# Scores of two heads as two matmuls in separate row tiles and banks, in a chunked linear-attention and two-layer MLP kernel

## The chip, the cores and the metric

The kernel runs on one core of a Trainium2 chip. The metric is the device time of one execution in microseconds (us); lower is better.

## The reference

The reference computes a recurrent linear attention and, on its result, two feed-forward layers. Cut to what matters here:

```python
# r, k, v, w: (4 batches, 8 heads, 768 steps, 48); u: (8, 48)
for t in range(S):
    cur = einsum('bhd,bhe->bhde', u * k[t], v[t])
    y[t] = einsum('bhd,bhde->bhe', r[t], state + cur)
    state = w[t][:, :, :, None] * state + einsum('bhd,bhe->bhde', k[t], v[t])
x = y as (3072 tokens, 384)
h = x @ w_in;  x = (h * clip(h + 3, 0, 6) / 6) @ w_out        # 384 -> 2048 -> 384
xn = x / rms(x) * rms_g
out = (silu(xn @ w_gate) * (xn @ w_val)) @ w_out2             # 384 -> 1536 -> 384
```

## The kernel before, in words

**Attention by chunks.** The 768 steps are cut into 6 chunks of 128. In a chunk there are 16 units, each a pair of heads of one batch. The first head of a unit lies in partitions 0 to 47, the second in partitions 64 to 111, and 48 to 63 are padding, so most operations of a unit work on 112 partitions (`DP`). For a unit, VectorE makes the running product of the decays `cum` (L530), its reciprocal (L538) and the scaled keys `ki` (L545). The decayed queries `rd` (L285) come from VectorE in the early stages and from GpSimd later. ScalarE makes `kd` from `ki` (L387).

**The scores** of both heads come from one fp32 matmul (L862): `ki` is the stationary operand, 112 rows by 128 columns, and `rdb` the moving one, 112 by 256. `rdb` is a block form of `rd`: head 0's queries in its rows and the first 128 columns, head 1's in its rows and the last 128, zeros elsewhere. The zeros are written once (L691), and ScalarE copies the queries in, two copies per unit (L382, in `rdb_copy`). An fp32 matmul runs as two passes, each with its own weight load; so the trace counts two MATMUL and two LDWEIGHTS for each. After the scores TensorE transposes `kd` (L869, one pass).

VectorE multiplies the scores by the causal mask (`mask_scores`, L551, into `att`), and ScalarE copies the transposed keys to `kdT` (`kdT_copy`, L392). Later TensorE does the unit's outputs (`outputs`): queries by the state (L883), the new state term `kdT` by `v` (L888), and `att` by `v` for each head (L892, four passes for the two heads). VectorE then updates the state, one instruction per head (`update_state`, L559).

**Banks.** For units after the first 8 of the run (`turns` is 1) the scores have bank 5 (`ps_s`), and the transposed keys and the state term have bank 6 (`ps_t`). The first 8 units take turns between two sets (`turns` is 2), with the transposed keys in another bank again (`ps_h`).

**The MLP beside it.** The first MLP layer runs in passes of 16 steps. A step `f` makes one slice of 128 hidden features (`up`, nine matmuls, L806 to L808), passes it through ScalarE (L407), VectorE (`hidden`, L590), ScalarE (L415) and GpSimd (L721), and multiplies the slice made two steps before into the output (`down`, nine matmuls, L822). Attention runs one chunk ahead of it, one unit per step. The order of the work on every engine is written out by hand in each engine's `run1`. On TensorE a step of the steady stage is: up(f), outputs of unit f-1, down(f-2), at each fourth unit a transpose of the attention result (L901), scores of unit f. In the last step of a pass the scores stand right behind the outputs, ahead of the down product (`soon`).

**The stages**, by the time in the profile, in us: to 44, the first 8 units with no MLP beside them; to 100, units 8 to 15, one in two steps of 256 tokens; to 161, chunk 1 beside 16 steps of 256 tokens; to 525, chunks 2 to 5 beside steps of 512 tokens, 16 units in each 91 us; from there to 1049.8 no attention: the last pass of the first layer and the whole second layer.

The waits for results of other engines stand in `scores` and `outputs` of the tensor block, `mask_scores` and `update_state` of the vector block, and `kdT_copy` of the scalar block. Every engine takes its instructions in program order.

Of the kernel before, what the change touches and what calls it, by code (L numbers as in the profile page):

```python
# [34 lines left out]
P = 128  # L35
# [24 lines left out]
def build(nc, wrkT, vrkN, u, w_in, w_out, w_gate, w_val, w_out2, rms_g, out, x2_dram):  # L60
    with ExitStack() as ctx:
# [29 lines left out]
        rd = sa("rd", [P, URING, C])  # L91
        rdb = sa("rdb", [P, 2, 2, C])
        ki = sa("ki", [P, 2, C])
# [18 lines left out]

        bank = [ctx.enter_context(nc.psum_tensor(f"bank{i}", [P, 512], F32)) for i in range(8)]
        ps_h = bank[0:2]
        ps_o = bank[2:5]
        ps_s, ps_t, ps_y = bank[5:8]
        ps_v = bank[5:7]

        def attn_banks(c, i):


            if isinstance(c, int) and c == 0 and i < HU:
                return (ps_s, ps_o[0])[i % 2], (ps_t, ps_o[1])[i % 2], ps_h[i % 2], 2
            return ps_s, ps_t, ps_t, 1

        def yT_bank(c, b):

            return ps_o[2] if isinstance(c, int) and c == 0 and b < HU // PAIRS else ps_y

# [11 lines left out]
        s_id = sem("s_id")  # L141
        NCONST = 8
        s_cum, s_inv, s_rd, s_rdb, s_ki = (sem(n) for n in ("s_cum", "s_inv", "s_rd", "s_rdb", "s_ki"))
        s_kd, s_kdT = sem("s_kd"), sem("s_kdT")
# [221 lines left out]
        def _(act):  # L366
# [9 lines left out]

            def rdb_copy(n, i):

                act.wait_ge(s_rd, n + 1)
                for j in range(2):  # L380
                    rows = slice(HI2 * j, HI2 * j + D)
                    act.activation(rdb[rows, i % 2, j, :], rd[rows, i % URING, :], ACT.Copy).then_inc(s_rdb, 1)  # L382

            def kd_mul(n, i):
# [5 lines left out]
            def kdT_copy(c, i):  # L390
                act.wait_ge(p_kt, unit(c, i) + 1)
                act.activation(kdT[:, i % 2, :], attn_banks(c, i)[1][:, 0:DP], ACT.Copy).then_inc(s_kdT, 1)  # L392

# [46 lines left out]
            def run1(e, ca, par_a, steps, pieces, norm=None, **ends):  # L440
                run = Run(steps, **ends)
                for s, (f, i, o) in enumerate(steps):
                    todo = list(range(*pieces[s]))
                    if i is not None and i == run.first and not run.begun:
                        rdb_copy(unit(ca, i), i)
                        kd_mul(unit(ca, i), i)
# [5 lines left out]
                    if nxt:  # L452
                        rdb_copy(unit(*nxt), nxt[1])
# [67 lines left out]
        def _(dve):  # L521
# [26 lines left out]
            def mask_scores(c, i):  # L548

                dve.wait_ge(p_sc, unit(c, i) + 1)  # L550
                dve.tensor_tensor(att[:, i % 2, :, :], attn_banks(c, i)[0][:, 0:2 * C].rearrange("p (j t) -> p j t", j=2),  # L551
                                  mask[:, :].unsqueeze(1).broadcast_to([P, 2, C]), ALU.mult).then_inc(s_mask, 1)

            def update_state(c, i):

                dve.wait_ge(p_st, unit(c, i) + 1)
                for j in range(2):
                    rows, cols = slice(HI2 * j, HI2 * j + D), slice(j * D, (j + 1) * D)
                    dve.scalar_tensor_tensor(out=state[rows, i, cols], in0=state[rows, i, cols],  # L559
                                             scalar=cum[rows, i % URING, C:C + 1],  # L560
                                             in1=attn_banks(c, i)[2][rows, P + j * D:P + (j + 1) * D],
                                             op0=ALU.mult, op1=ALU.add).then_inc(s_state, 1)
# [237 lines left out]
        def _(pe):  # L800
# [54 lines left out]
            def scores(c, i):  # L855

                n, q = unit(c, i), i % 2
                bank_s, bank_k, bank_sum, turns = attn_banks(c, i)
# [12 lines left out]
            def outputs(c, i):  # L871
# [4 lines left out]
                if pair == 0:  # L876
# [3 lines left out]
                    else:  # L880
# [3 lines left out]
                          skip_group_check=True)  # L884
                bank_k, bank_sum, turns = attn_banks(c, i)[1:]
                if bank_k is not bank_sum:
                    need(pe, s_state, 2 * (n - turns + 1))
# [138 lines left out]
```

## Time and profile before

| what | us |
|---|---|
| median of 3 runs | 1052.88 |
| lowest and highest run | 1051.67, 1052.96 |
| profiled execution, first to last instruction (span) | 1049.8 |
| TensorE matmul busy in it | 1016.2 |
| VectorE, ScalarE, GpSimd busy | 607.0, 409.7, 300.3 |

The profile is of one execution. The page gives no time for it but the span, so 1049.8 us is that execution's own time from its first to its last instruction, and what lies around the span (the start and end of the program) is about 3.1 us when the median is set against it. In the timeline a row merges neighbouring instructions of the same line: 0.59 x2 means that two instructions took 0.59 us from the start of the first to the end of the last. Ends of matmuls are modelled, and matmuls overlap; the distance from start to start is what one takes from the engine.

### The profile page before, as it was taken

Reading aid. Unit: us, or ns where it says so; the run is one execution under the profiler, and the core shown is the slowest. Engines: PE = TensorE matmul, PEld = TensorE weight load, DVE = VectorE, ACT = ScalarE, POOL = GpSimd, SP = SyncE. Lnnn points to the kernel's source line nnn. Section 1 sums busy time; section 2 is a strip of 40 time slices with the busy share of each in tenths; the row PEclk is TensorE's granted clock in tenths of the full one; section 3 lists DMA queues with packets and bytes.
Section 4 is the critical chain, followed back from the end, with each engine's and each line's share of the span. In section 5 each row is a group of like instructions: output and inputs, shape, how many; then the busy total and the mean of one; then the engine's idle time right before and its main releaser. Section 6 shows DMA issues by size and latency. Waiting matters only on the chain.

```text
span 1049.8 us, 14975 instructions
## 1 busy us (share of the span) xinstructions
PE 1016.2 (97%) x5100; PEld 851.1 (81%) x5100; DVE 607.0 (58%) x1121; ACT 409.7 (39%) x901; POOL 300.3 (29%) x323
## 2 busy tenths in 40 slices
PE   4889999999999999999999899999999999999998
PEld 4779998888888888888887688888888888888887
DVE  7777887666665766666458646336336345345332
ACT  4455555444443544544354522322322322312222
POOL 5574544443433434344343300100101001001000
PEclk9999999999999999999999999999999999999999
DMA  8542332212211311220042300100100000000000
GB/s 210 144 122 83 74 85 77 68 46 76 67 45 45 95 47 45 75 67 22 0 147 79 127 17 1 61 0 12 48 0 30 30 0 30 30 0 0 31 1 30
DMA packets 30674, 56.87 MB, mean 54 GB/s; under 512 B 2736, under 2 KB 21168, under 8 KB 30640
## 3 DMA queue, kind: packets, MB, share of 16 engines
q1 hardware_dynamic: 20848, 43.06, 14.5%
q10 hardware_dynamic: 9792, 13.37, 4.4%
q8 instruction: 19, 0.31, 0.1%
q14 instruction: 15, 0.12, 0.0%
HBM read 46.60 MB, written 9.83 MB: 54 GB/s over the span
## 4 chain that ended last, share of the span: by engine, by line
PE 81%; DVE 9%; issue 4%; ACT 3%; POOL 2%; DMA 1%; ACTq 0%; DVEq 0%; POOLq 0%; SPq 0%
PE bank L822 29%; PE bank L806 14%; PE bank L808 14%; PE bank L807 14%; PE bank L862 3%; PE bank L892 3%; DVE ki L538 2%; PE bank L883 2%; PE bank L888 1%; DVE act_g L590 1%; DVE cum L530 1%; PE bank L901 1%; DVE w_dn L597 1%; PE bank L869 1%; POOL gs L721 1%
## 5 line engine op out<-in xcount | busy, mean ns | idle before, releaser
L822 PE MATMUL bank<-gs,w_dn 128*128 128x512 f32 (+1 forms) x1656 | 383.6, 377 | 0.4 <-POOL gs L721 0.4
L822 PEld LDWEIGHTS bank<-gs,w_dn 128*128 128x128 f32 x1656 | 289.4, 189 | 52.4 <-POOL gs L721 1.2
L806 PE MATMUL bank<-xs,w_up 128*128 (+2 forms) x603 | 236.0, 391 | 3.4 <-DVE act_g L590 3.4
L808 PE MATMUL bank<-xs,w_up 128*128 (+2 forms) x603 | 226.5, 376 | 0.0
L807 PE MATMUL bank<-xs,w_up 128*128 (+2 forms) x603 | 225.8, 374 | 0.0
L721 POOL TENSOR_TENSOR gs<-act_g,gs 128x512 fp32r<-128x512 f32 (+1 forms) x112 | 128.8, 1150 | 264.0 <-ACT gs L415 263.8
L672 DVE TENSOR_TENSOR act_u<-act_u,bank 128x512 f32<-128x512 f32 x72 | 49.5, 688 | 153.9 <-ACT act_u L481 153.9
L806 PEld LDWEIGHTS bank<-xs,w_up 128*128 128x128 f32 x603 | 114.1, 189 | 28.6 <-DVE act_g L590 4.3
L808 PEld LDWEIGHTS bank<-xs,w_up 128*128 128x128 f32 x603 | 113.9, 189 | 21.1
L807 PEld LDWEIGHTS bank<-xs,w_up 128*128 128x128 f32 x603 | 114.3, 189 | 19.4 <-issue 1.4
L407 ACT ACTIVATE act_u<-bank,half 128x512 f32<-128x512 f32 (+1 forms) x112 | 69.8, 623 | 124.9 <-PE bank L808 118.9
L485 ACT ACTIVATE gs<-act_g 128x512 fp32r<-128x512 f32 x72 | 45.5, 632 | 155.8 <-DVE act_g L678 155.8
L590 DVE SCALAR_TENSOR_TENSOR act_g<-act_u,bank 128x512 f32<-128x512 f32 (+1 forms) x112 | 68.2, 609 | 55.0 <-ACT act_u L407 54.5
L481 ACT ACTIVATE act_u<-bank 128x512 f32<-128x512 f32 x72 | 42.9, 595 | 142.3 <-PE bank L808 142.3
L538 DVE RECIPROCAL ki<-cum 112x128 f32<-112x128 f32 x96 | 90.6, 944 | 0.4
L754 POOL TENSOR_TENSOR xs<-ntmp,xs 128x1536 f32 (+1 forms) x6 | 21.6, 3592 | 236.2 <-ACT xs L437 236.2
L415 ACT ACTIVATE gs<-act_g 128x512 fp32r<-128x512 f32 (+1 forms) x112 | 62.8, 561 | 43.6 <-DVE act_g L590 43.4
L678 DVE TENSOR_TENSOR act_g<-act_u,bank 128x512 f32<-128x512 f32 x72 | 49.6, 688 | 51.8 <-PE bank L808 51.7
L862 PE MATMUL bank<-rdb,ki 112*128 112x256 f32 x192 | 63.5, 413 | 14.9 <-DVE ki L545 14.9
L682 DVE TENSOR_TENSOR gs<-act_g,gs 128x512 fp32r<-128x512 f32 x72 | 52.6, 730 | 36.9 <-ACT gs L485 36.3
L382 ACT ACTIVATE rdb<-rd 48x128 f32<-48x128 f32 x192 | 58.4, 304 | 31.5 <-DVE rd L285 14.8
L551 DVE TENSOR_TENSOR att<-bank,mask 128x256 f32<-128x256 f32 x96 | 39.9, 416 | 46.4 <-PE bank L862 45.9
(75 smaller groups left out, 1233.5 us busy)
## 6 DMA issues: line engine op xcount, KB each, us to landing
inT<-in_wrkT SPq DMA_DIRECT2D x48, 288.0 KB, 4.7
inN<-in_vrkN SPq DMA_DIRECT2D x24, 576.0 KB, 4.2
raw<-in_w_out ACTq DMA_DIRECT2D x28, 192.0 KB, 2.4
x_dram<-xo SPq DMA_DIRECT2D x6, 768.0 KB, 3.3
x<-x_dram SPq DMA_DIRECT2D x6, 768.0 KB, 4.4
out<-xo SPq DMA_DIRECT2D x5, 768.0 KB, 3.3
raw<-in_w_in ACTq DMA_DIRECT2D x16, 192.0 KB, 3.4
raw<-in_w_gate ACTq DMA_DIRECT2D x12, 192.0 KB, 2.5
```

What stands on the lines that cost most here:

```text
L382: act.activation(rdb[rows, i % 2, j, :], rd[rows, i % URING, :], ACT.Copy).then_inc(s_rdb, 1)
L407: act.activation(act_u[:, f % 2, tok], ps_h[f % 2][:, tok], ACT.Relu, scale=1.0 / 6.0, bias=half[:, 0:1]).then_inc(s_u, 1)
L415: act.activation(gs[:, f % GRING, 0, tok], act_g[:, f % 2, tok], ACT.Copy).then_inc(s_ghi, 1)
L538: dve.reciprocal(ki[0:DP, i % 2, :], cum[0:DP, i % URING, 1:C + 1]).then_inc(s_inv, 1)
L590: dve.scalar_tensor_tensor(out=act_g[:, f % 2, tok], in0=act_u[:, f % 2, tok], scalar=1.0, in1=ps_h[f % 2][:, tok], op0=ALU.min, op1=ALU.m ...
L682: dve.tensor_tensor(gs[:, f % GRING, 1, :], act_g[:, f % 2, :], gs[:, f % GRING, 0, :].bitcast(F32), ALU.subtract).then_inc(s_hlo, 1)
L721: pool.tensor_tensor(gs[:, f % GRING, 1, tok], act_g[:, f % 2, tok], gs[:, f % GRING, 0, tok].bitcast(F32), ALU.subtract).then_inc(s_glo, 1)
L806: pe.matmul(dst, w_hi, x_hi, start=first, stop=False)
L807: pe.matmul(dst, w_hi, x_lo, start=False, stop=False)
L808: last = pe.matmul(dst, w_lo, x_hi, start=False, stop=end)
L822: last = pe.matmul(ps_o[m][:, tok], w[:, wp, m * P:(m + 1) * P], gs[:, f % GRING, xp, tok], start=f == 0 and a == 0, stop=f == nf - 1 and ...
L862: pe.matmul(bank_s[:, 0:2 * C], ki[0:DP, q, :], rdb[0:DP, q, :, :].rearrange("p j t -> p (j t)"), start=True, stop=True).then_inc(p_sc, 1)
```

## The change

- The tile `rdb`, its memset, its semaphore and ScalarE's two copies per unit are gone.
- `scores` makes two fp32 matmuls. For head j it takes rows 64j to 64j+47 of `ki` as the stationary and of `rd` as the moving operand (48 rows, 128 columns), and writes to bank j of a pair of banks. Each is two passes, so the unit has four passes of 128 moving columns where it had two of 256.
- A pair of banks is allocated as one tensor. After the first 8 units: bank 5 holds the scores of head 0 and the transposed keys (columns 256 on), bank 6 the scores of head 1 and the state term (columns 128 on). The first 8 units use two such pairs in turn, and for them the transposed keys stay in a bank of their own.
- So waits move. `scores` now waits for the state update and the `kdT` copy of the unit before (two before in the first 8) ahead of its first matmul; it waited for the mask there, and for the state only ahead of the transpose. With shared banks `mask_scores` waits for the transpose too, and `kdT_copy` for the mask.
- In `outputs` the state-term matmul comes behind the wait for the mask; it stood ahead of it.

```diff
-        rdb = sa("rdb", [P, 2, 2, C])
...
         def attn_banks(c, i):
             if isinstance(c, int) and c == 0 and i < HU:
-                return (ps_s, ps_o[0])[i % 2], (ps_t, ps_o[1])[i % 2], ps_h[i % 2], 2
-            return ps_s, ps_t, ps_t, 1
+                return (ps_st, ps_o01)[i % 2], ps_h[i % 2], 2
+            return ps_st, ps_st[:, 0, :], 1
+
+        KCOL = 2 * P
+
+        def keys_apart(c, i):
+            return attn_banks(c, i)[2] == 2
...
-            def rdb_copy(n, i):
-
-                act.wait_ge(s_rd, n + 1)
-                for j in range(2):
-                    rows = slice(HI2 * j, HI2 * j + D)
-                    act.activation(rdb[rows, i % 2, j, :], rd[rows, i % URING, :], ACT.Copy).then_inc(s_rdb, 1)
-
...
                 act.wait_ge(p_kt, unit(c, i) + 1)
-                act.activation(kdT[:, i % 2, :], attn_banks(c, i)[1][:, 0:DP], ACT.Copy).then_inc(s_kdT, 1)
+                if not keys_apart(c, i):
+                    act.wait_ge(s_mask, unit(c, i) + 1)
+                act.activation(kdT[:, i % 2, :], attn_banks(c, i)[1][:, KCOL:KCOL + DP], ACT.Copy).then_inc(s_kdT, 1)
...
                 dve.wait_ge(p_sc, unit(c, i) + 1)
-                dve.tensor_tensor(att[:, i % 2, :, :], attn_banks(c, i)[0][:, 0:2 * C].rearrange("p (j t) -> p j t", j=2),
+                if not keys_apart(c, i):
+                    dve.wait_ge(p_kt, unit(c, i) + 1)
+                dve.tensor_tensor(att[:, i % 2, :, :], attn_banks(c, i)[0][:, :, 0:C],
                                   mask[:, :].unsqueeze(1).broadcast_to([P, 2, C]), ALU.mult).then_inc(s_mask, 1)
...
-            dve.memset(rdb[:, :, :, :], 0.0).then_inc(const, 1)
...
                 pe.wait_ge(s_ki, n + 1)
-                need(pe, s_mask, n - turns + 1)
-                pe.wait_ge(s_rdb, 2 * (n + 1))
-                pe.matmul(bank_s[:, 0:2 * C], ki[0:DP, q, :], rdb[0:DP, q, :, :].rearrange("p j t -> p (j t)"),
-                          start=True, stop=True).then_inc(p_sc, 1)
+                pe.wait_ge(s_rd, n + 1)
+                need(pe, s_kdT, n - turns + 1)
+                need(pe, s_state, 2 * (n - turns + 1))
+                for j in range(2):
+                    rows = slice(HI2 * j, HI2 * j + D)
+                    last = pe.matmul(bank_s[:, j, 0:C], ki[rows, q, :], rd[rows, i % URING, :], start=True, stop=True)
+                last.then_inc(p_sc, 1)
                 pe.wait_ge(s_kd, n + 1)
-                if bank_k is bank_sum:
-                    need(pe, s_state, 2 * n)
-                else:
-                    need(pe, s_kdT, n - turns + 1)
-                pe.transpose(bank_k[:, 0:DP], kd[0:DP, q, :], ident[0:DP, 0:DP]).then_inc(p_kt, 1)
+                pe.transpose(bank_k[:, KCOL:KCOL + DP], kd[0:DP, q, :], ident[0:DP, 0:DP]).then_inc(p_kt, 1)
...
-                pe.matmul(bank_sum[0:DP, P:P + W2], kdT[:, q, :], v[:, cols], start=True, stop=True).then_inc(p_st, 1)
                 pe.wait_ge(s_mask, n + 1)
+                pe.matmul(attn_banks(c, i)[0][0:DP, 1, P:P + W2], kdT[:, q, :], v[:, cols], start=True, stop=True).then_inc(p_st, 1)
```

## Rows read from the trace of the kernel before

**Rows 1.** The page, part 1: busy time, share of the span, instructions.

```profile
PE 1016.2 (97%) x5100; PEld 851.1 (81%) x5100; DVE 607.0 (58%) x1121; ACT 409.7 (39%) x901; POOL 300.3 (29%) x323
```

**Rows 2.** Busy time by stretch: stretch, its length, each engine, granted clock, DMA share, GB/s.

```profile
100.00:161.00 61.00, 58.58 (x469) 54.87 (x468) 50.12 (x119) 33.59 (x98) 29.48 (x43) 1.00 0.31 78
...
252.00:343.00 91.00, 90.72 (x478) 75.96 (x477) 57.62 (x125) 41.69 (x104) 38.05 (x44) 1.00 0.22 62
```

**Rows 3.** Timeline of one unit in the steady stage: start, length, engine, line.

```profile
303.61 0.59 PE L862 MATMUL bank<-rdb,ki 112*128 112x256 f32 x2
...
304.04 0.26 PE L869 MATMUL bank<-ident,kd 112*128 112x112 f32 x1
...
304.24 0.42 DVE L551 TENSOR_TENSOR att<-bank,mask 128x256 f32<-128x256 f32 x1 [1.04 <-PE bank L862]
...
304.33 0.26 ACT L392 ACTIVATE kdT<-bank 128x112 f32<-128x112 f32 x1 [1.31 <-PE bank L869]
...
306.21 0.36 PE L883 MATMUL bank<-state,rd 112*128 112x96 f32 x2
```

**Rows 4.** Timeline of one unit's outputs in the steady stage.

```profile
300.66 0.36 PE L883 MATMUL bank<-state,rd 112*128 112x96 f32 x2
...
300.97 0.53 PEld L892 LDWEIGHTS bank<-inN,att 128*128 128x128 f32 x4
...
301.42 0.77 PEld L822 LDWEIGHTS bank<-gs,w_dn 128*128 128x128 f32 x4
```

**Rows 5.** Line 862, the whole run: count, shortest, median and longest in ns.

```profile
L862 PE MATMUL bank<-rdb,ki x192: 377/379/796, 10.7 to 517.4; 112*128 112x256 f32 x192
```

**Rows 6.** Timeline of the stage with one unit in two steps.

```profile
58.34 0.63 ACT L382 ACTIVATE rdb<-rd 48x128 f32<-48x128 f32 x2
...
59.75 0.40 ACT L387 ACTIVATE kd<-ki,cum 112x128 f32<-112x128 f32 x1 [0.78 <-DVE ki L545]
...
61.24 0.46 PE L883 MATMUL bank<-state,rd 112*128 112x96 f32 x2 [0.62 <-ACT kdT L392]
```

**Rows 7.** Timeline around the second unit of the first 512-token pass.

```profile
166.90 0.66 PE L862 MATMUL bank<-rdb,ki 112*128 112x256 f32 x2
...
167.15 0.55 DVE L559 SCALAR_TENSOR_TENSOR state<-state,cum,bank 48x48 f32<-48x48 f32 x2
...
167.85 0.29 PE L869 MATMUL bank<-ident,kd 112*128 112x112 f32 x1 [0.29 <-DVE state L559]
```

**Rows 8.** Timeline around the last unit of that pass.

```profile
244.03 0.56 DVE L559 SCALAR_TENSOR_TENSOR state<-state,cum,bank 48x48 f32<-48x48 f32 x2 [2.16 <-PE bank L888]
...
244.23 0.66 PE L862 MATMUL bank<-rdb,ki 112*128 112x256 f32 x2
...
244.73 0.28 PE L869 MATMUL bank<-ident,kd 112*128 112x112 f32 x1
```

**Rows 9.** Line 869, the whole run: idle before it, us and times.

```profile
  issue: 7.1, 15
```

**Rows 10.** Timeline of two units beside steps of 256 tokens.

```profile
131.45 0.27 ACT L392 ACTIVATE kdT<-bank 128x112 f32<-128x112 f32 x1
...
132.25 0.40 DVE L551 TENSOR_TENSOR att<-bank,mask 128x256 f32<-128x256 f32 x1
...
132.34 0.36 PE L883 MATMUL bank<-state,rd 112*128 112x96 f32 x2
...
134.09 0.55 DVE L559 SCALAR_TENSOR_TENSOR state<-state,cum,bank 48x48 f32<-48x48 f32 x2
...
134.32 0.60 PE L862 MATMUL bank<-rdb,ki 112*128 112x256 f32 x2
```

**Rows 11.** Timeline in the first stage.

```profile
30.54 0.55 DVE L559 SCALAR_TENSOR_TENSOR state<-state,cum,bank 48x48 f32<-48x48 f32 x2
...
30.67 1.22 PE L862 MATMUL bank<-rdb,ki 112*128 112x256 f32 x2 [0.72 <-DVE ki L545]
...
33.12 0.39 DVE L551 TENSOR_TENSOR att<-bank,mask 128x256 f32<-128x256 f32 x1
```

More of the change, by code:

```diff
@@ L111, in build @@
         nt = sb("nt", [P, TT])
[L113 to L117, printed above, removed]
+        ps_h = [ctx.enter_context(nc.psum_tensor(f"bank{i}", [P, 512], F32)) for i in range(2)]
+        ps_o01 = ctx.enter_context(nc.psum_tensor("bank23", [P, 2, 512], F32))
+        ps_o2 = ctx.enter_context(nc.psum_tensor("bank4", [P, 512], F32))
+        ps_st = ctx.enter_context(nc.psum_tensor("bank56", [P, 2, 512], F32))
+        ps_y = ctx.enter_context(nc.psum_tensor("bank7", [P, 512], F32))
+        ps_o = [ps_o01[:, 0, :], ps_o01[:, 1, :], ps_o2]
+        ps_v = [ps_st[:, 0, :], ps_st[:, 1, :]]
         def attn_banks(c, i):
             if isinstance(c, int) and c == 0 and i < HU:
-                return (ps_s, ps_o[0])[i % 2], (ps_t, ps_o[1])[i % 2], ps_h[i % 2], 2
-            return ps_s, ps_t, ps_t, 1
+                return (ps_st, ps_o01)[i % 2], ps_h[i % 2], 2
[3 more added lines that the diff above has]
+            return attn_banks(c, i)[2] == 2
         def yT_bank(c, b):
-            return ps_o[2] if isinstance(c, int) and c == 0 and b < HU // PAIRS else ps_y
+            return ps_o2 if isinstance(c, int) and c == 0 and b < HU // PAIRS else ps_y
         ldT = [sem(f"ldT{i}") for i in range(2)]
@@ L141, in build @@
         s_id = sem("s_id")
-        NCONST = 8
-        s_cum, s_inv, s_rd, s_rdb, s_ki = (sem(n) for n in ("s_cum", "s_inv", "s_rd", "s_rdb", "s_ki"))
+        NCONST = 7
+        s_cum, s_inv, s_rd, s_ki = (sem(n) for n in ("s_cum", "s_inv", "s_rd", "s_ki"))
         s_kd, s_kdT = sem("s_kd"), sem("s_kdT")
@@ L444, in run1 @@
                     if i is not None and i == run.first and not run.begun:
-                        rdb_copy(unit(ca, i), i)
                         kd_mul(unit(ca, i), i)
@@ L452, in run1 @@
                     if nxt:
-                        rdb_copy(unit(*nxt), nxt[1])
                         if f is None and todo:
@@ L560, in update_state @@
                                              scalar=cum[rows, i % URING, C:C + 1],
-                                             in1=attn_banks(c, i)[2][rows, P + j * D:P + (j + 1) * D],
+                                             in1=attn_banks(c, i)[0][rows, 1, P + j * D:P + (j + 1) * D],
                                              op0=ALU.mult, op1=ALU.add).then_inc(s_state, 1)
@@ L857, in scores @@
                 n, q = unit(c, i), i % 2
-                bank_s, bank_k, bank_sum, turns = attn_banks(c, i)
+                bank_s, bank_k, turns = attn_banks(c, i)
                 pe.wait_ge(s_ki, n + 1)
-                need(pe, s_mask, n - turns + 1)
-                pe.wait_ge(s_rdb, 2 * (n + 1))
-                pe.matmul(bank_s[:, 0:2 * C], ki[0:DP, q, :], rdb[0:DP, q, :, :].rearrange("p j t -> p (j t)"),
-                          start=True, stop=True).then_inc(p_sc, 1)
-                pe.wait_ge(s_kd, n + 1)
-                if bank_k is bank_sum:
-                    need(pe, s_state, 2 * n)
-                else:
-                    need(pe, s_kdT, n - turns + 1)
-                pe.transpose(bank_k[:, 0:DP], kd[0:DP, q, :], ident[0:DP, 0:DP]).then_inc(p_kt, 1)
+                pe.wait_ge(s_rd, n + 1)
[5 more added lines that the diff above has]
+                last.then_inc(p_sc, 1)
+                pe.wait_ge(s_kd, n + 1)
+                pe.transpose(bank_k[:, KCOL:KCOL + DP], kd[0:DP, q, :], ident[0:DP, 0:DP]).then_inc(p_kt, 1)
             def outputs(c, i):
@@ L884, in outputs @@
                           skip_group_check=True)
-                bank_k, bank_sum, turns = attn_banks(c, i)[1:]
-                if bank_k is not bank_sum:
-                    need(pe, s_state, 2 * (n - turns + 1))
-                pe.matmul(bank_sum[0:DP, P:P + W2], kdT[:, q, :], v[:, cols], start=True, stop=True).then_inc(p_st, 1)
                 pe.wait_ge(s_mask, n + 1)
+                pe.matmul(attn_banks(c, i)[0][0:DP, 1, P:P + W2], kdT[:, q, :], v[:, cols], start=True, stop=True).then_inc(p_st, 1)
                 for j in range(2):
```

## The prediction

> **What bounds the kernel now.** I read the busy times first. TensorE is busy with matmuls for 1016.2 of 1049.8 us [rows 1]. The stretches then say where that is a bound. In a steady pass of 91 us (16 units) TensorE is busy 90.72 us and VectorE 57.62; in the 61 us of chunk 1, which runs beside steps of 256 tokens, TensorE is busy 58.58 and VectorE 50.12 [rows 2]. So in the steady stage each nanosecond that a unit takes from TensorE is a nanosecond of the end, ScalarE has half its time free, and only in the first 44 us and in part of the next 56 do other engines set the pace. The change touches nothing behind 525 us, where the attention has ended.
>
> Next, one unit closely. The two passes of the scores start at 303.61 and the transpose of the keys at 304.04: the scores take 0.43 us of TensorE, 0.217 a pass [rows 3]. Where the moving operand is short, the weight load is what a pass costs: the four loads of the output passes begin at 300.97 and the next line's load at 301.42, 0.112 us each, though these passes have 48 columns [rows 4].
>
> **Part 1: the four passes of the scores.** Streaming 128 fp32 columns takes half of 0.217, 0.108 us, and loading 128 columns of weights 0.112. One behind the other, four passes take 4 x 0.112 = 0.45 us for 0.43: +0.01 us a unit. The trace has no matmul of 64 rows or fewer, so two things about it are unknown.
>
> *Overlap.* The heads stand in different rows and write to different banks, so passes of different heads might run together. In program order (head 0 twice, head 1 twice) only the two in the middle are neighbours. The bounds are 0 and two whole passes, 0.22 us; I take one pass, 0.11, for those neighbours.
>
> *Changing the shape of the array*, once before the scores and once behind them. Lower bound 0. Upper bound: the engine empties and then loads its weights uncovered. A pass of the scores lasts 379 ns [rows 5] but occupies 217, so 0.16 us of it is depth. An uncovered load shows at a restart: the two passes of L883 take 0.46 us after an idle stretch [rows 6] and 0.36 in the steady stage [rows 4], so 0.10. Together 0.26 a change, 0.52 a unit. I take 0.10 a change, the uncovered load alone: the restart is the nearest row to a load that can't be prefetched, and that the depth is paid too no row suggests. That is 0.20 a unit.
>
> Sum: 0.01 - 0.11 + 0.20 = **+0.10 us a unit**, between -0.21 and +0.53. It counts in full for the 64 units beside 512-token steps and the 16 of chunk 1, and for half of it in the 8 units of the stage before, where TensorE waits for ScalarE's copy (0.62 us, [rows 6]): 84 units, **+8.4 us**.
>
> The Trainium skill, TensorEngine Tiling, section Tiling Modes (Key Properties), says that changing the tiling mode drains the engine, which speaks against this change. No row of this trace shows a change of mode. By it the sum would be nearer to the upper bound.
>
> **Part 2: ScalarE's copies go.** Two copies, 0.63 us a unit, leave ScalarE [rows 6]. Next in its queue is `kd`, which waits for `ki` (0.78 us in [rows 6]); the queries are always made before `ki`. What becomes free is waiting time for `kd`: **0**. The memset and its count in the constants' semaphore cost nothing that can be seen either. On TensorE the wait for the copies becomes one for `rd`, which comes earlier.
>
> **Part 3: the state wait ahead of the scores.** Before, TensorE could make the scores while VectorE still updated the state of the unit before; only the transpose waited. In the second unit of a pass the scores start at 166.90, the state is done at 167.15 + 0.55 = 167.70 and the transpose starts at 167.85 [rows 7]. With the wait in front, the scores start at about 167.73 and the transpose 0.43 later, at 168.16: +0.31 us. In the last unit of the pass the scores start at 244.23, the state ends at 244.59 and the transpose starts at 244.73 [rows 8]; with the wait in front it starts at about 244.61 + 0.43 = 245.04: +0.31 again. The other 14 units of a steady pass have the state 0.9 to 1.2 us before the scores. These late states are the idle time before the transposes, 15 times in the run [rows 9]. So 2 units x 4 passes x 0.31 = **+2.5 us**.
>
> In chunk 1 there are 9 late states. One: the scores start at 134.32 and the state ends at 134.09 + 0.55 = 134.64 [rows 10]; seven cost 0.31 and two, where the state is only 0.20 late, 0.22: 2.6 us. Behind the waiting scores stand the transpose and the next up product, and behind those every other engine; so this is not recovered.
>
> In the first 8 units the wait is for the state two units back. There the state update starts at 30.54 and lasts 0.55, and the scores started at 30.67 [rows 11]: they move by 0.4 us. Who waits for them is the mask at 33.12 [rows 11], 1.2 us behind their end, so: 0.
>
> **Part 4: mask behind the transpose, keys' copy behind the mask.** In the steady stage the transpose ends at 304.30 and the mask started at 304.24; it moves by 0.1 to 304.33, ends at 304.75, and the copy (0.26) ends at 305.03, for a use at 306.21 [rows 3]: 0. Beside 256-token steps there is only half as long, and at the first unit of a group of four VectorE is late with the mask: the keys' copy ran at 131.45, the mask until 132.65, and L883 started at 132.34 [rows 10]. Then the copy ends at 132.93 and L883 starts at 132.95, 0.6 late, in 3 units: 1.8 us. Since TensorE is then 0.6 behind, the following unit's state wait (0.31, three of the 9 above) vanishes: net 0.9. With part 3, chunk 1 gets 2.6 + 0.9 = **+3.5 us**. The state term behind the mask wait costs 0, because the copy that it needs has already waited for the mask.
>
> **Sum.** 8.4 + 2.5 + 3.5 = 14.4 us. The durations come from the profiled execution, span 1049.8 us; the median, 1052.88, holds 3.1 us more around it, which the change doesn't touch. 1052.9 + 14.4 = **1067.3 us**. A measurement of this kernel can tell about 0.2%, 2.1 us, from no change.
>
> **Rivals.** *A, the heads run together* (ends faster): the row tiles work side by side and changing shape is free. For it: disjoint rows and banks, one semaphore only on the last matmul. Against it: passes are issued in order, and loads have a pace of 0.112 us however short the pass is [rows 4]. At the full overlap a unit costs 0.21 us less: 84 x -0.21 = -17.6, with 6.0 of waits -11.6: 1041 us. It decides below -6.0/84 = -0.07 us a unit; with one pass overlapped and free changes (-0.10) the time is 1050.5. The same page, section Tiling Modes, says that different tiles can load weights and multiply in parallel; no row here shows it.
>
> *B, the array empties at each change*: +0.53 us a unit, 84 x 0.53 = 44.5, with the waits 50.5: 1103 us. For it: the depth of 0.16 us is real, and a partial sum under way can't change its path. Against it: no row shows that depth paid.
>
> *C, nothing overlaps and nothing is paid*: the split does not do what it says, the passes go one behind the other at the load's pace: 84 x 0.01 + 6.0 = 6.8: 1059.7 us. TensorE's rows in this trace behave like that everywhere.
>
> **Chances.** Forecast (+0.05 to +0.2 a unit) 0.30; C (around 0) 0.20; B and what lies between it and the forecast 0.15; A, half or whole, 0.27; and 0.08 for a small overlap that just pays for the 6 us of waits. So faster 0.27, same 0.08, slower 0.65. The range takes in C, the half overlap and most of A on one side (down to 1044, -0.18 a unit) and changes of 0.2 us each on the other (0.30 a unit, 25 + 6 us, and a margin for more waits: 1092). Within the slower cases alone it would be 1057 to 1092.
>
> **What would show it.** In the profile of the changed kernel: L862's line with four MATMUL and four LDWEIGHTS a unit; from the first score pass to the transpose 0.43 us where C holds, 0.5 to 0.6 by the forecast (the gap at the entry or at the exit), 0.9 or more by B, 0.35 or less by A. Next, idle time before the scores released by the state update, twice in each steady pass, and none before the transpose. Three waits of 0.6 us before L883 for the keys' copy in chunk 1. A steady pass of 91 us should take 0.6 + 16 x 0.10 = 2.2 us more. ScalarE should lose its 192 copies, some 60 us of busy time, with no effect. I am wrong in sign if the four passes take under 0.36 us with the changes, and wrong in the mechanism if the steady pass grows by waits that I put at 0, such as the mask or the copy.

## The result and the profile after

The changed kernel takes **1069.4 us** (median of 4 runs, 1069.2 to 1071.2) against 1052.9 us for the kernel before, measured beside it. The ratio is 1.0161, with a 95% interval of 1.0149 to 1.0174: slower by 16.5 us. The prediction was 1067.3 us. Run once more later, it gave 1071.8 us and a ratio of 1.0173 (1.0159 to 1.0187); so two medians of one kernel can lie 2.4 us apart. One execution of the kernel before, at a mean granted clock of 0.72, took 1797 us and is left out. What lies around the span is 1.7 to 1.8 us in each execution that has both times; the 3.1 us given ahead of the prediction set the median against the span of a shorter execution.

From the page of the changed kernel, part 1 and two groups of part 5 (part 1 is to be read against [rows 1]):

```profile
PE 1027.8 (96%) x5292; PEld 843.8 (79%) x5292; DVE 599.2 (56%) x1120; ACT 360.8 (34%) x709; POOL 300.9 (28%) x323
...
L867 PE MATMUL bank<-rd,ki 48*128 48x128 f32 x384 | 50.0, 338 | 22.2 <-DVE ki L546 11.7
...
L395 ACT ACTIVATE kdT<-bank 128x112 f32<-128x112 f32 x96 | 25.1, 261 | 131.4 <-DVE att L554 130.7
```

and the scores' group from the page of the kernel before:

```profile
L862 PE MATMUL bank<-rdb,ki 112*128 112x256 f32 x192 | 63.5, 413 | 14.9 <-DVE ki L545 14.9
```

ScalarE lost its 192 copies and 49 us of busy time. TensorE has 192 passes more, as forecast (384 for 192 on the scores' line). But the union of the scores' passes is *smaller*, 50.0 us for 63.5: they overlap. And the copy of the transposed keys now waits for the mask, 130.7 us in all.

This is the timeline of unit 57, the one of [rows 3], in the changed kernel:

```profile
314.64 0.30 PEld L867 LDWEIGHTS bank<-rd,ki 48*128 48x128 f32 x4 [0.35 <-issue]
314.64 0.49 PE L867 MATMUL bank<-rd,ki 48*128 48x128 f32 x4
315.06 0.14 PEld L870 LDWEIGHTS bank<-ident,kd 112*128 112x128 f32 x1
315.06 0.32 PE L870 MATMUL bank<-ident,kd 112*128 112x112 f32 x1
...
315.15 0.48 PE L808 MATMUL bank<-xs,w_up 128*128 x1
...
315.49 0.42 DVE L554 TENSOR_TENSOR att<-bank,mask 128x256 f32<-128x256 f32 x1 [1.34 <-PE bank L870]
```

From the first score pass to the transpose (called the score slot below) it is 0.42 us, where it was 0.43. What is new stands around it. The weight load of the scores, which ran ahead under the matmul before it, now begins with its own matmul, after 0.35 us in which TensorE loaded nothing. The transpose too begins together with its load, and it takes 0.32 us where it took 0.26.

The late state of the first unit of a pass, second unit's scores, one steady pass after the one of [rows 7]:

```profile
267.50 0.55 DVE L562 SCALAR_TENSOR_TENSOR state<-state,cum,bank 48x48 f32<-48x48 f32 x2
...
268.10 0.49 PE L867 MATMUL bank<-rd,ki 48*128 48x128 f32 x4 [0.51 <-DVE state L562]
...
268.52 0.32 PE L870 MATMUL bank<-ident,kd 112*128 112x112 f32 x1
```

The scores start 0.05 us behind the end of the state, and nothing waits before the transpose any more. That is the moved wait, as foreseen. The transpose starts 0.47 us behind the state (268.52 against 268.05); in the kernel before it was 0.15 [rows 7].

Stage lengths, from the start of the scores of one unit to that of another, in the profiled executions (units are numbered over the run; 32, 48, 64 and 80 begin the steady passes; the last column runs from the last unit's scores to the end of the span):

| kernel | to 8 | 8-16 | 16-32 | 32-48 | 48-64 | 64-80 | 80-95 | to the end | span |
|---|---|---|---|---|---|---|---|---|---|
| before | 41.6 | 55.6 | 65.8 | 91.3 | 90.9 | 91.0 | 80.8 | 532.7 | 1049.8 |
| changed | 42.1 | 57.2 | 70.4 | 94.2 | 93.7 | 93.7 | 83.6 | 532.9 | 1067.8 |

So 11.1 us of the 18.0 between the spans come from the four steady passes, 4.6 from chunk 1, and 2.1 from what is before it. Of these 2.1, 1.5 come with a stretch at half clock that only the changed kernel's execution has (see The clock).

### The profile page after: what moved, and what is told of

The parts are those of the page before. It is cut to its first block, busy times and chain, and to the rows that moved or that the text cites. A ratio compares the mean times of both kernels' runs of the same rounds, so it can differ in the third digit from the quotient of the medians.

```text
span 1067.8 us, 15278 instructions
## 1 busy us (share of the span) xinstructions
PE 1027.8 (96%) x5292; PEld 843.8 (79%) x5292; DVE 599.2 (56%) x1120; ACT 360.8 (34%) x709; POOL 300.9 (28%) x323
## 3 DMA queue, kind: packets, MB, share of 16 engines
q1 hardware_dynamic: 20848, 43.06, 14.4%
## 4 chain that ended last, share of the span: by engine, by line
PE 84%; DVE 9%; issue 3%; ACT 2%; DMA 1%; POOL 0%; ACTq 0%; DVEq 0%; POOLq 0%; SPq 0%
PE bank L824 29%; PE bank L808 14%; PE bank L810 14%; PE bank L809 13%; PE bank L867 3%; PE bank L890 3%; PE bank L884 2%; DVE ki L539 2%; PE bank L870 2%; PE bank L887 2%; DVE cum L531 1%; DVE act_g L593 1%; PE bank L899 1%; DVE w_dn L600 1%; DMA inT<-in_wrkT 1%
## 5 line engine op out<-in xcount | busy, mean ns | idle before, releaser
L808 PEld LDWEIGHTS bank<-xs,w_up 128*128 128x128 f32 x603 | 118.9, 197 | 23.7 <-DVE act_g L593 4.5
L810 PEld LDWEIGHTS bank<-xs,w_up 128*128 128x128 f32 x603 | 114.0, 189 | 21.3
L809 PEld LDWEIGHTS bank<-xs,w_up 128*128 128x128 f32 x603 | 114.4, 190 | 19.5 <-issue 1.4
L593 DVE SCALAR_TENSOR_TENSOR act_g<-act_u,bank 128x512 f32<-128x512 f32 (+1 forms) x112 | 68.2, 609 | 57.5 <-ACT act_u L410 56.7
L418 ACT ACTIVATE gs<-act_g 128x512 fp32r<-128x512 f32 (+1 forms) x112 | 63.9, 571 | 73.3 <-DVE act_g L593 73.2
L867 PE MATMUL bank<-rd,ki 48*128 48x128 f32 x384 | 50.0, 338 | 22.2 <-DVE ki L546 11.7
L395 ACT ACTIVATE kdT<-bank 128x112 f32<-128x112 f32 x96 | 25.1, 261 | 131.4 <-DVE att L554 130.7
```

The lines of the kernel that those rows point to most:

```text
L418: act.activation(gs[:, f % GRING, 0, tok], act_g[:, f % 2, tok], ACT.Copy).then_inc(s_ghi, 1)
L593: dve.scalar_tensor_tensor(out=act_g[:, f % 2, tok], in0=act_u[:, f % 2, tok], scalar=1.0, in1=ps_h[f % 2][:, tok], op0=ALU.min, op1=ALU.m ...
L808: pe.matmul(dst, w_hi, x_hi, start=first, stop=False)
L809: pe.matmul(dst, w_hi, x_lo, start=False, stop=False)
L810: last = pe.matmul(dst, w_lo, x_hi, start=False, stop=end)
L867: last = pe.matmul(bank_s[:, j, 0:C], ki[rows, q, :], rd[rows, i % URING, :], start=True, stop=True)
```

## The experiments

Ten kernels were run, each against the kernel before on the same chip. Their stages, in the same form. The last column is the time at half the granted clock in the stages 8-16 and 16-32 of the profiled execution; the changed kernel has 3.4, 0 there and the kernel before 0, 0. No steady pass of any kernel has any, so the columns from 32 on compare without it.

| kernel | median us | to 8 | 8-16 | 16-32 | 32-48 | 48-64 | 64-80 | 80-95 | to the end | half clock |
|---|---|---|---|---|---|---|---|---|---|---|
| waits_only | 1064.3 | 42.2 | 56.1 | 71.3 | 92.6 | 92.4 | 92.4 | 82.3 | 533.4 | 0, 3.4 |
| two_padded | 1064.0 | 42.7 | 59.1 | 70.1 | 92.8 | 92.5 | 92.5 | 82.3 | 533.1 | 6.8, 0 |
| same_rows | 1087.0 | 43.8 | 58.5 | 74.5 | 97.2 | 96.8 | 96.8 | 86.4 | 532.9 | 3.4, 3.4 |
| four_changes | 1116.0 | 43.5 | 61.1 | 78.3 | 102.8 | 102.5 | 102.5 | 91.8 | 533.4 | 6.8, 3.4 |
| state_first | 1062.1 | 41.7 | 56.9 | 70.2 | 92.5 | 92.2 | 92.2 | 82.1 | 532.7 | 3.4, 3.4 |
| mask_chain | 1057.9 | 41.8 | 56.2 | 69.0 | 92.0 | 91.6 | 91.4 | 81.5 | 532.7 | 0, 0 |
| copies_kept | 1071.9 | 42.0 | 61.3 | 70.6 | 94.2 | 93.8 | 93.8 | 83.6 | 532.7 | 13.6, 0 |
| one_head | 1069.1 | 42.5 | 57.7 | 70.2 | 94.1 | 93.6 | 93.7 | 83.5 | 532.7 | 6.8, 0 |
| wait_between | 1070.4 | 41.6 | 57.5 | 70.2 | 94.2 | 93.7 | 93.7 | 83.3 | 533.0 | 3.4, 0 |
| changed_again | 1071.8 | 42.3 | 57.5 | 73.3 | 94.2 | 93.7 | 93.7 | 83.6 | 532.7 | 3.4, 6.8 |

### The array: same_rows, four_changes, one_head

**same_rows** keeps the two changes of shape and takes the overlap away: both matmuls read the first head's 48 rows, and the second head's scores are not computed.

```diff
-                    rows = slice(HI2 * j, HI2 * j + D)
-                    last = pe.matmul(bank_s[:, j, 0:C], ki[rows, q, :], rd[rows, i % URING, :], start=True, stop=True)
+                    last = pe.matmul(bank_s[:, j, 0:C], ki[0:D, q, :], rd[0:D, i % URING, :], start=True, stop=True)
```

> The changed kernel, but both score matmuls read the first head's 48 rows, so the second head's scores are not computed. The shape still changes twice a unit, but both matmuls stand in one row tile. Theory 1: no overlap, four passes one behind the other, from the first pass to the transpose 0.63 to 0.65 us for 0.42, 84 units x 0.21 = 18 us more: 1085 to 1090. Rival (the records only look parallel, the overlap brings nothing): within 3 us of the changed kernel, 1069.

Measured: 1087.0 us, ratio 1.0328 (1.0310 to 1.0347). One unit of its timeline (TensorE):

```profile
338.13 0.71 PE L866 MATMUL bank<-rd,ki 48*128 48x128 f32 x4
338.77 0.32 PE L869 MATMUL bank<-ident,kd 112*128 112x112 f32 x1
```

0.64 us for the slot that took 0.42, and the median steady unit takes 5.93 us for 5.72: the overlap is worth 0.21 us a unit. In all it is 17.6 us over the changed kernel's first median, 15.2 over its second, and 11.9 in the four steady passes. The rival falls.

**four_changes** puts the transpose between the heads.

```diff
-                for j in range(2):
-                    rows = slice(HI2 * j, HI2 * j + D)
-                    last = pe.matmul(bank_s[:, j, 0:C], ki[rows, q, :], rd[rows, i % URING, :], start=True, stop=True)
-                last.then_inc(p_sc, 1)
+                pe.matmul(bank_s[:, 0, 0:C], ki[0:D, q, :], rd[0:D, i % URING, :], start=True, stop=True)
                 pe.wait_ge(s_kd, n + 1)
                 pe.transpose(bank_k[:, KCOL:KCOL + DP], kd[0:DP, q, :], ident[0:DP, 0:DP]).then_inc(p_kt, 1)
+                rows = slice(HI2, HI2 + D)
+                pe.matmul(bank_s[:, 1, 0:C], ki[rows, q, :], rd[rows, i % URING, :], start=True, stop=True).then_inc(p_sc, 1)
```

> The changed kernel with the transpose of the keys put between the two heads' score matmuls: four changes of shape a unit and no overlap. Theory 1: two more changes at 0.18 us and 0.21 us of lost overlap, 0.57 us a unit, 84 x 0.57 = 48 us over the changed kernel: 1110 to 1125. Rival (what stands before the scores is a wait for other engines and not the change of shape): as same_rows, about 1088.

Measured: 1116.0 us, ratio 1.0602 (1.0583 to 1.0621), 46.6 us over the changed kernel for 48 expected. TensorE in one unit:

```profile
340.82 0.39 PE L824 MATMUL bank<-gs,w_dn 128*128 128x512 f32 x1
341.14 0.49 PE L865 MATMUL bank<-rd,ki 48*128 48x128 f32 x2
341.55 0.32 PE L867 MATMUL bank<-ident,kd 112*128 112x112 f32 x1
341.80 0.48 PE L869 MATMUL bank<-rd,ki 48*128 48x128 f32 x2
342.21 0.50 PE L808 MATMUL bank<-xs,w_up 128*128 x1
```

The two passes of one head take 0.41 us here from their start to the next line's, nearly as much as the four of both heads in the changed kernel (0.42). The transpose takes 0.25 where it occupied about 0.11 in the kernel before (an estimate: 0.34 from the transpose to the second pass of the next up product, less 0.23 for the first one). The price comes with the change between the 48-row matmuls and the full-height work around them, and it is paid each time. It isn't the waits in front of the scores: waits_only has the same ones (for the copies in place of `rd`) and no gap.

**one_head** leaves the second head's matmul out (its scores are not computed).

> The changed kernel without the second head's score matmul; its scores are not computed, and the mask reads the first head's twice. Theory 1 (the second head runs wholly beside the first): the same distance from the first score pass to the transpose, 0.42 us, and the same time as the changed kernel, 1069. Rival (the overlap is partial): 0.05 to 0.1 us a unit less, 1061 to 1065.

Measured: 1069.1 us, ratio 1.0159 (1.0145 to 1.0173). The same time as with both heads, and a score slot of 0.416 us for 0.422 in the median steady unit. The second head is free. The rival falls.

### One matmul or two, in the old shape: waits_only, two_padded

**waits_only** goes back to one matmul of 112 rows from the padded copies, and keeps the new banks of keys and state and all moved waits. The scores' part of its edit (the copies, their semaphore and the mask's view of the scores follow it):

```diff
...
-                for j in range(2):
-                    rows = slice(HI2 * j, HI2 * j + D)
-                    last = pe.matmul(bank_s[:, j, 0:C], ki[rows, q, :], rd[rows, i % URING, :], start=True, stop=True)
-                last.then_inc(p_sc, 1)
+                pe.matmul(bank_s[:, 0, 0:2 * C], ki[0:DP, q, :], rdb[0:DP, q, :, :].rearrange("p j t -> p (j t)"),
+                          start=True, stop=True).then_inc(p_sc, 1)
```

> The changed kernel with the scores made again by one matmul of 112 rows from the zero-padded copies; its bank layout and all of its moved waits stay. Theory 1 (the two changes of the array's shape cost 0.18 us each, the overlap of the heads gives 0.21 back, net +0.15 us a unit; the waits are small): about 3 us over the kernel before, 1054 to 1058. Rival (the moved waits carry most of the loss): 1064 or more.

Measured: 1064.3 us, ratio 1.0113 (1.0095 to 1.0131). **My theory lost here**: the waits cost 11.4 us by themselves, not 3, and the rival's number came true. The array's part is still there, since the median unit in waits_only takes as long as before (within 0.01 us) and in the changed kernel 0.14 us longer; but the two don't add up (below). Nor is this the price of the same waits in the changed kernel. Its late state, the one shown above:

```profile
266.04 0.55 DVE L572 SCALAR_TENSOR_TENSOR state<-state,cum,bank 48x48 f32<-48x48 f32 x2
...
266.74 0.67 PE L876 MATMUL bank<-rdb,ki 112*128 112x256 f32 x2 [0.68 <-ACT rdb L391]
...
267.25 0.26 PE L879 MATMUL bank<-ident,kd 112*128 112x112 f32 x1
```

The scores start 0.15 us behind the state and the slot is 0.51, so the transpose comes 0.65 behind the state; in the changed kernel it is 0.05, 0.42 and 0.47. (The releaser named is not the one that counts: that copy is for the next unit.)

**two_padded** makes two matmuls of the old shape.

```diff
                 for j in range(2):
-                    rows = slice(HI2 * j, HI2 * j + D)
-                    last = pe.matmul(bank_s[:, j, 0:C], ki[rows, q, :], rd[rows, i % URING, :], start=True, stop=True)
+                    last = pe.matmul(bank_s[:, j, 0:C], ki[0:DP, q, :], rdb[0:DP, q, j, :], start=True, stop=True)
                 last.then_inc(p_sc, 1)
```

> As waits_only, but the scores are two matmuls of 112 rows and 128 columns each from the zero-padded copies, to the two banks: twice the passes, no 48-row tile, so no change of shape and no overlap. Theory 1: from the first score pass to the transpose 0.45 us for 0.43, so 1 to 2 us over waits_only, 1055 to 1060. Rival (twice the passes and the second bank are what costs): as slow as the changed kernel, 1069.

Measured: 1064.0 us, ratio 1.0107 (1.0089 to 1.0125), the same as waits_only.

```profile
309.06 0.61 PE L877 MATMUL bank<-rdb,ki 112*128 112x128 f32 x4
309.51 0.26 PE L880 MATMUL bank<-ident,kd 112*128 112x112 f32 x1
```

Four passes of 128 columns take 0.444 us in the median unit for 0.433, +0.01 as worked out, and its steady passes are within 0.15 us of those of waits_only. Neither the number of passes nor the second bank is what costs.

### The waits one by one: state_first, mask_chain

Both start from the kernel before and only add waits.

```diff
                 need(pe, s_mask, n - turns + 1)
+                need(pe, s_kdT, n - turns + 1)
+                need(pe, s_state, 2 * (n - turns + 1))
```

> The kernel before, with one thing added: the scores also wait for the state update and the keys' copy of the unit before. Theory 1 (two waits moved, each with a price of its own): about 6 us over the kernel before, of which 0.9 to 1.0 in each of the four steady passes, 1057 to 1060. By the prediction's working it would be 5 us, 1058. Rival (this wait alone is nearly the whole loss of waits_only): 1062 or more.

Measured: 1062.1 us, ratio 1.0084 (1.0069 to 1.0098). A steady pass takes 1.1 to 1.3 us more; I had 0.6 in the prediction and 0.9 to 1.0 here. Each of the two late states of a pass costs 0.6 us, and no other unit changes. Here the scores start 0.24 us behind the state and the transpose 0.77.

```diff
+                if attn_banks(c, i)[3] == 1:
+                    act.wait_ge(s_mask, unit(c, i) + 1)
...
+                if attn_banks(c, i)[3] == 1:
+                    dve.wait_ge(p_kt, unit(c, i) + 1)
...
+                pe.wait_ge(s_mask, n + 1)
                 pe.matmul(bank_sum[0:DP, P:P + W2], kdT[:, q, :], v[:, cols], start=True, stop=True).then_inc(p_st, 1)
-                pe.wait_ge(s_mask, n + 1)
```

> The kernel before, with these waits added: the mask waits for the transpose, the keys' copy for the mask, the state term for the mask. Theory 1: about 4 us over the kernel before, 0.6 in each steady pass at the first unit of each group of four, and 1.8 or more in chunk 1: 1055 to 1059. By the prediction's working it would be 2 us, 1055. Rival (these waits cost nothing alone): 1053.

Measured: 1057.9 us, ratio 1.0055 (1.0041 to 1.0069). A steady pass takes 0.4 to 0.7 us more, which the prediction had at nothing: 0.3 us at unit 4 of the pass, 0.13 at units 8 and 12, the units in which the mask is late. Unit 56, one of them, in mask_chain:

```profile
304.65 0.40 DVE L555 TENSOR_TENSOR att<-bank,mask 128x256 f32<-128x256 f32 x1
...
305.15 0.27 ACT L394 ACTIVATE kdT<-bank 128x112 f32<-128x112 f32 x1 [1.48 <-DVE att L555]
...
305.52 0.30 PEld L887 LDWEIGHTS bank<-state,rd 112*128 112x128 f32 x2 [0.31 <-issue]
305.56 0.43 PE L887 MATMUL bank<-state,rd 112*128 112x96 f32 x2
```

The copy ends at 305.42. Where nothing is late, the weight load of this line starts 0.23 us ahead of its matmul (310.98 and 311.21 in the unit behind this one). The last up pass starts at 305.26 and takes 0.23, so the matmul's old start would be 305.49, 0.07 behind the copy's end. Yet it starts 0.07 late, since the load follows the copy by 0.11; and the load is uncovered, so the two passes take 0.43 us in place of 0.36. So the slack counts to the start of the load, and not to that of the matmul.

The two parts bring 9.2 and 5.1 us, together 14.3, where waits_only has 11.4. The medians mix in the clock; in the steady passes it is 4.8 and 2.4 us, together 7.2, for 5.8. That the shorter wait is partly free behind the longer one is not what these show: the mask's units cost the same in both kernels (2.3 us in the four passes), and the late states cost 4.8 us in state_first and 3.6 in waits_only. The wait for ScalarE's copies stands behind the wait for the state in state_first and ahead of it in waits_only; whether that is the reason was not tried.

### The copies and the order of the passes: copies_kept, wait_between

**copies_kept** is the changed kernel in which ScalarE still makes the copies, which nothing reads; the two score matmuls are written on two lines.

> The changed kernel, in which ScalarE still makes the two copies of the queries per unit, which nothing reads; the two score matmuls stand on lines of their own. Theory 1: with the keys' copy held back by the mask ScalarE is late at the start of a pass, so leaving out its copies is worth 0.26 us a pass and 1 to 2 us in all: 1070 to 1072. Rival (the prediction's: the copies are worth nothing): 1069.4. The lines show whether the second matmul's first pass starts before the first matmul's second.

Measured: 1071.9 us, ratio 1.0182 (1.0168 to 1.0196). In the steady passes the copies cost 0.1 us a pass or less, against my 0.26, and 0.2 us in chunk 1; the difference stands in units 8 to 15, 61.3 us for 57.2. There the granted clock shows longer stretches at half speed in the profiled execution, 13.6 us for 3.4 (stretch, its length, TensorE busy, granted clock, DMA share, GB/s):

```profile
56.00:58.00 2.00, 2.00 (x11) 0.50 0.58 186
...
80.00:82.00 2.00, 2.00 (x11) 0.50 0.34 103
82.00:84.00 2.00, 2.00 (x12) 0.50 0.38 101
```

By the price of 1.5 us for 3.4 (below), the 10.2 us more at half clock would make 4.5 us, and the stage is 4.1 longer: the clock alone can account for it. Nor do the medians show a worth of the copies: 1071.9 with them, 1069.4 and 1071.8 without. The two lines answer the other question:

```profile
318.82 0.37 PE L875 MATMUL bank<-rd,ki 48*128 48x128 f32 x1
318.82 0.37 PE L877 MATMUL bank<-rd,ki 48*128 48x128 f32 x1
319.03 0.27 PE L875 MATMUL bank<-rd,ki 48*128 48x128 f32 x1
319.04 0.27 PE L877 MATMUL bank<-rd,ki 48*128 48x128 f32 x1
319.24 0.32 PE L880 MATMUL bank<-ident,kd 112*128 112x112 f32 x1
```

The passes alternate: the second matmul (L877) makes its first pass beside the first matmul's first. Both passes of both heads overlap, so all of the overlap's 0.21 us is there.

**wait_between** moves the wait for the state to between the two matmuls.

```diff
                 need(pe, s_kdT, n - turns + 1)
+                pe.matmul(bank_s[:, 0, 0:C], ki[0:D, q, :], rd[0:D, i % URING, :], start=True, stop=True)
                 need(pe, s_state, 2 * (n - turns + 1))
-                for j in range(2):
-                    rows = slice(HI2 * j, HI2 * j + D)
-                    last = pe.matmul(bank_s[:, j, 0:C], ki[rows, q, :], rd[rows, i % URING, :], start=True, stop=True)
+                second = slice(HI2, HI2 + D)
+                last = pe.matmul(bank_s[:, 1, 0:C], ki[second, q, :], rd[second, i % URING, :], start=True, stop=True)
```

> The changed kernel with the wait for the state update moved from ahead of the first head's score matmul to between the two. Theory 1 (a wait that is already met costs nothing and the passes still alternate; where the state is late the first head goes ahead): 0 to 2 us less than the changed kernel, 1067 to 1069, score slot 0.42 us in the median unit. Rival (a wait between them keeps the engine from alternating the passes of the two matmuls, so the overlap goes): as same_rows, slot 0.64 us, about 1087.

> The changed kernel once more, as the reference for wait_between on the same chip: 1069 us. Half-clock stretches of 3.4 us behind idle stretches of TensorE in the first 120 us come and go between executions of one kernel; each costs up to 1.7 us, so single executions should spread over some 2 us.

Measured: 1070.4 us, ratio 1.0174 (1.0160 to 1.0187), against 1071.8 and 1.0173 for the changed kernel beside it. The median slot is 0.422 us and the passes still alternate, so a wait that is met doesn't keep them apart. The steady passes are as long as in the changed kernel: letting the first head go ahead gains nothing, since the transpose still comes 0.47 us behind the late state. At those states the first head's passes run alone, up to 0.52 us ahead of the state.

### The clock

The changed kernel loses 1.5 us between units 12 and 13 (9.61 us for 8.11) at a place where its instructions do nothing else than before. Busy time by stretch (stretch, its length, TensorE busy, granted clock, DMA share, GB/s), of the changed kernel:

```profile
75.00:76.00 1.00, 0.00 (x0) 1.00 0.00 0
76.00:77.00 1.00, 0.25 (x2) 1.00 0.26 51
...
79.00:80.00 1.00, 1.00 (x7) 0.50 0.51 140
80.00:81.00 1.00, 1.00 (x7) 0.50 0.59 181
```

and of the kernel before:

```profile
75.00:76.00 1.00, 0.00 (x0) 1.00 0.00 0
76.00:77.00 1.00, 0.23 (x2) 1.00 0.14 32
...
79.00:80.00 1.00, 1.00 (x11) 1.00 0.91 325
80.00:81.00 1.00, 1.00 (x11) 1.00 0.05 6
```

In both, TensorE waits here for more than 2 us (2.03 and 2.18). In the one execution the clock then falls to 1.2 GHz, half of 2.4, for 3.4 us; in the other it doesn't. Such stretches come and go between executions of one kernel: state_first ran with spans of 1058.4 and 1058.8 us at a mean clock of 0.998 and of 1060.3, 1060.6 and 1061.4 at 0.995; changed_again shows another one in chunk 1, of 6.8 us (73.3 us for 70.4), behind a wait of 1.64 us that the changed kernel has too, without a fall. They can explain the spread of 2 to 3 us within a kernel. Of the twelve profiles ten have a stretch at 77 to 85 us or at 106 us; the kernel before and mask_chain have none. With one profile of most kernels it isn't shown whether the change makes them more frequent. They don't explain the 16.5 us: at a mean clock of 0.998 or 0.997 the changed kernel's first runs have spans of 1067.5 to 1067.8 us and the kernel before 1049.6 to 1052.8.

## Why the prediction was right, and where it was off

**The sign and the size** came out: +14.4 us forecast, +16.5 measured, within the range. The parts were less good than their sum, and it is partly luck that it came so near: errors of both signs meet in it, and 1.5 us of the span's difference are the clock's.

**Part 1, the array: +0.10 us a unit forecast, +0.14 measured**, the sum of three distances in the median steady unit (last down pass to scores 0.232, then 0.326 us; scores to transpose 0.433, then 0.423; transpose to the second up pass 0.342, then 0.401). Both unknowns were mis-sized, in opposite directions:

- *Overlap*: I took 0.11 and the bounds allowed 0.22. It is 0.21 (same_rows). The step that failed is "only the two in the middle are neighbours": the passes of the two matmuls alternate. Rival A's mechanism is real, in full. This is where the Trainium skill, TensorEngine Tiling, section Tiling Modes, has it that different tiles load weights and multiply in parallel; this trace agrees (starts 7 ns apart).
- *Changing the shape*: I took 0.10 a change, the uncovered load alone. It is 0.20 going in (the distance to the scores grows by 0.09, and their first pass lasts 0.373 us for the 0.272 of the same pass in two_padded, an uncovered load of 0.10) and 0.16 coming back (the last pass streams for 0.107 us, the transpose starts 0.10 behind that, and lasts 0.06 longer), 0.35 a unit, between my 0.20 and rival B's 0.52. So some 0.1 of what I called the depth is paid as well at each change. The same page and section say that a change of mode drains the engine; the gap of about 0.1 us at each change fits that, while rival B's full 0.16 isn't paid.

With 0.21 gained and 0.35 paid, 0.14 us is lost. The saving is real; the way in and out costs more.

**Where the loss of the steady passes lies.** Units are counted from the start of their scores to the next ones', by their number in the pass; the sums are over the four passes, in us. The forecast's shares are worked out from its terms.

| units | forecast | changed | waits_only | state_first | mask_chain |
|---|---|---|---|---|---|
| 0, 1, 14, 15 (a late state) | 4.0 | 3.3 | 3.6 | 4.8 | 0.1 |
| 4, 8, 12 (a late mask) | 1.2 | 2.4 | 2.3 | 0.0 | 2.3 |
| the nine others | 3.6 | 5.4 | -0.1 | 0.0 | 0.0 |
| sum | 8.8 | 11.1 | 5.8 | 4.8 | 2.4 |

**84 units was too many.** The array costs 0.13 to 0.17 us in nine of 16 units of a steady pass. In the seven others TensorE waits anyway, and over the four passes they take 0.2 us less than in waits_only, not more. From waits_only to the changed kernel a steady pass grows by 1.2 to 1.5 us, not by 16 x 0.14 = 2.2. So the array adds 5.1 us over waits_only in the medians and 5.3 in the steady passes, where I had 8.4.

**Parts 3 and 4, the waits: +6.0 us forecast, +11.4 measured** in waits_only, of which 5.8 in the steady passes for 2.5. The places were right for the states: two late ones a pass.

*Part 3* holds in the changed kernel: "the transpose 0.43 later" put it 0.46 us behind the state, where it was 0.15; it is 0.47 to 0.48, and the units with a late state cost less than forecast (3.3 for 4.0). It doesn't hold with one matmul in the old shape, where the transpose comes 0.65 (waits_only) and 0.77 (state_first) behind the state. There the slot is longer behind a wait than in a stream, 0.51 and 0.53 us for 0.43; in the changed kernel it is 0.42 in both, since its first load is uncovered anyway. Why the scores start 0.05, 0.15 and 0.24 us behind the state in the three kernels is not shown; the order of the waits differs (above).

*Part 4* is the step that failed: 0 for the steady stage. It was reckoned on unit 57, where the mask is early. In the first units of a group of four the mask is late here too, and the slack was left unreckoned. In the kernel before the mask of unit 56 ended at 300.21; a copy right behind it would end at 300.50, and the matmul started at 300.66 [rows 4]. Even so 0.16 us seems left. But the copy starts 0.1 us behind the mask, and what waits for it is the weight load, which stood 0.23 us ahead of the matmul. From there come the 0.13 us of units 8 and 12 in mask_chain and waits_only. In the changed kernel the same unit 56 shows how the two costs hide in each other:

```profile
310.61 0.40 DVE L554 TENSOR_TENSOR att<-bank,mask 128x256 f32<-128x256 f32 x1
...
311.10 0.27 ACT L395 ACTIVATE kdT<-bank 128x112 f32<-128x112 f32 x1 [1.48 <-DVE att L554]
...
311.48 0.32 PEld L884 LDWEIGHTS bank<-state,rd 112*128 112x128 f32 x2
311.61 0.36 PE L884 MATMUL bank<-state,rd 112*128 112x96 f32 x2
```

The copy ends at 311.37, and the load starts only at 311.48, 0.13 ahead of its matmul in place of 0.23. But the matmul starts 0.23 behind the up pass before it (311.38) and its passes take 0.36, as in the kernel before: nothing is lost at this place. As I read it, the change of shape has already made TensorE 0.14 late, and the wait is met meanwhile. Only in unit 4, where the mask is later, does the wait still cost (0.3 us).

In chunk 1 the wait is there in three units as forecast (0.52 us, and the load uncovered), shown for unit 24 by

```profile
136.06 0.40 DVE L554 TENSOR_TENSOR att<-bank,mask 128x256 f32<-128x256 f32 x1
...
136.55 0.27 ACT L395 ACTIVATE kdT<-bank 128x112 f32<-128x112 f32 x1 [1.33 <-DVE att L554]
...
136.93 0.30 PEld L884 LDWEIGHTS bank<-state,rd 112*128 112x128 f32 x2 [0.69 <-issue]
136.96 0.43 PE L884 MATMUL bank<-state,rd 112*128 112x96 f32 x2 [0.52 <-ACT kdT L395]
```

Chunk 1 takes 4.6 us more in all, for 5.1 forecast (3.5 of waits and 16 x 0.10).

**Part 2, the copies: 0 forecast.** True within 0.1 us a pass in the steady stage and 0.2 in chunk 1; in units 8 to 15 the clock covers what there might be.

**Rival C** (nothing overlaps, nothing is paid, 1059.7) is what two_padded does, and it came to 1064.0 because the waits were priced too low. What was left open: the array's new form with the old waits. The change gives the two heads a bank each, and all eight banks are in use, which is why keys and state term share them; a version without the waits needs another layout, and none was tried. No run points to a version that beats the kernel before: a visit to the 48-row shape costs 0.35 us and the scores of one unit give back 0.21. Two units' scores in one visit would give back 0.42, by this estimate 0.07 us for two units, far less than the waits cost (5.8 us in the steady passes of waits_only); that was not run either.

## What to carry to other kernels

Small row tiles do run side by side, but price the way in and out before counting on it: here 0.35 us for a visit, so a visit has to save more than that. When a wait is moved in front of a matmul, reckon its slack to the start of the weight load and add the uncovered load where it is missed. Look for the units in which a wait is tight, not at a middle one. And test parts alone, but read them as prices of that test kernel: waits and a longer path on the same engine hide in each other, and the same wait brought the transpose 0.77 us behind a late state in one test kernel, 0.65 in another and 0.47 in the changed one.

## What was not expected of the hardware

- Two fp32 matmuls in different rows of the array and different banks (called row tiles), one behind the other in the program, have their passes interleaved: first passes 7 ns apart, second passes 213 ns later, again 7 ns apart. A met semaphore wait between them changes nothing. The second one is free: a slot of 0.422 us with it, 0.416 without.
- The way into the 48-row shape costs 0.20 us and the way back 0.16, also when only a transpose stands between two visits (four_changes).
- A wait of 1.4 to 2.2 us on TensorE was followed by 3.4 or 6.8 us at half clock in some executions and not in others: the wait of 1.64 us at 104 us by none in the changed kernel, by 6.8 us in changed_again. The 3.4 us cost 1.5 us here.
